# All block scans on VectorE, and new places for the factor chain in a fused attention and expert kernel

**Profiler page.** How to read it: one execution, slowest core, us unless ns; L and a number is a source line. 1 busy time by engine, 2 the same in 40 slices (tenths; PEclk the granted TensorE clock), 3 DMA queues, 4 the chain that set the end, 5 groups by cost and what they waited for, 6 DMA issues and landing times.

```text
span 1343.7 us, 28933 instructions
## 1 busy us (share of the span) xinstructions
PE 1236.3 (92%) x12040; PEld 784.9 (58%) x12040; DVE 831.0 (62%) x1273; ACT 545.0 (41%) x1146; POOL 447.3 (33%) x654
## 2 busy tenths in 40 slices
PE   0476779999999999999999999999999999999999
PEld 0365646656565656666565656666565656666555
DVE  6988667674958657673958667573958565340101
ACT  2434453636363454545363354545363353421100
POOL 1505063543535250713535250714435350000000
PEclk9977789999999999999999999999999999999999
DMA  3941100101010201010010201011010100000000
GB/s 78 227 163 28 41 14 21 35 21 43 2 45 2 65 7 44 12 37 27 2 45 2 66 8 44 11 37 28 2 45 2 57 7 2 10 1 19 1 0 18
DMA packets 55522, 44.32 MB, mean 33 GB/s; under 512 B 39904, under 2 KB 45280, under 8 KB 55392
## 3 DMA queue, kind: packets, MB, share of 16 engines
q1 hardware_dynamic: 51936, 37.76, 11.0%
q10 hardware_dynamic: 3456, 4.72, 1.0%
HBM read 37.75 MB, written 7.08 MB: 33 GB/s over the span
## 4 chain that ended last, share of the span: by engine, by line
PE 71%; ACT 3%; DVE 3%; issue 1%; ACTq 0%; DVEq 0%
PE mo L555 23%; PE mo L569 17%; PE mo L562 12%; PE mo L576 7%; PE sc L647 3%; PE tr L613 2%; PE sc L676 1%; PE sc L653 1%; PE tr L696 1%; PE tr L666 1%; PE sc L640 1%; PE tr L705 1%; ACT MT L829 1%; ACT KT L827 1%; ACT L735 1%
## 5 line engine op out<-in xcount | busy, mean ns | idle before, releaser
L569 PE MATMUL mo<-x2T,w_sb 128*128 128x384 f32 x864 | 299.0, 494 | 0.0
L569 PEld LDWEIGHTS mo<-x2T,w_sb 128*128 128x128 f32 x864 | 157.9, 190 | 97.6 <-DVEq L956 1.3
L555 PE MATMUL mo<-xT,wv_sb 128*128 128x384 f32 x576 | 209.4, 500 | 1.7 <-DVEq L940 1.7
L555 PE MATMUL mo<-xT,wg_sb 128*128 128x384 f32 x576 | 202.6, 488 | 0.2 <-DVE xT L1071 0.2
L562 PE MATMUL mo<-h,wo_sb 128*128 128x384 f32 x576 | 198.8, 490 | 0.0
L555 PEld LDWEIGHTS mo<-xT,wg_sb 128*128 128x128 f32 x576 | 106.7, 190 | 67.9 <-issue 0.6
L562 PEld LDWEIGHTS mo<-h,wo_sb 128*128 128x128 f32 x576 | 104.8, 190 | 63.0 <-issue 1.6
L555 PEld LDWEIGHTS mo<-xT,wv_sb 128*128 128x128 f32 x576 | 103.5, 191 | 59.8 <-DVEq L940 2.3
L845 ACT COPY MK<-KT 96x768 f32<-96x768 f32 x80 | 73.8, 922 | 135.0 <-DVE KT L969 133.6
L979 DVE TENSOR_TENSOR QT<-QT,MB 96x768 f32<-96x768 f32 x96 | 101.6, 1058 | 30.9 <-PE sc L647 15.0
L735 ACT ACTIVATE h<-mo 128x384 f32<-128x384 f32 x96 | 47.1, 490 | 158.1 <-PE mo L555 157.6
(11 more groups left out here) (147 smaller groups left out, 1815.8 us busy)
## 6 DMA issues: line engine op xcount, KB each, us to landing
kn<-in_k_dram SPq DMA_DIRECT2D x16, 288.0 KB, 4.3
qn<-in_q_dram SPq DMA_DIRECT2D x16, 288.0 KB, 4.5
out_dram<-x2T ACTq DMA_DIRECT2D x24, 192.0 KB, 1.9
un<-in_a_re_dram SPq DMA_DIRECT2D x15, 288.0 KB, 3.2
un<-in_a_im_dram SPq DMA_DIRECT2D x15, 288.0 KB, 3.3
w_sb<-in_moe_w_dram SPq DMA_DIRECT2D x3, 1152.0 KB, 13.8
v_turned<-in_v_dram SPq DMA_DIRECT2D x8, 288.0 KB
vc<-in_v_dram SPq DMA_DIRECT2D x32, 72.0 KB, 2.3
```

Of the source, the lines that this page charges most:

```text
L555: last = nc.tensor.matmul(mo[bank][:, 0:TOK], w[:, c, g * P:(g + 1) * P], xT[:, c, :], start=c == 0, stop=c == KM - 1)
L569: last = nc.tensor.matmul(mo[bank][:, 0:TOK], w3_sb[i][:, c, g * P:(g + 1) * P], x2T[:, c, :], start=c == 0, stop=c == KM - 1)
```

**Timings so far.**

- median of 3 runs: 1344.52 us (1343.97 to 1344.58)
- profiled execution: 1345.96 us, span 1343.7 us
- TensorE matmul busy: 1236.3 us (92%)
- VectorE busy: 831.0 us (62%)
- ScalarE busy: 545.0 us (41%)
- GpSimd busy: 447.3 us (33%)
- mean granted TensorE clock: 0.978

**Computes.**

```python
def _attn_ref(q, k, v, a_re, a_im):            # B, H, S, D = 4, 8, 768, 48
    mag = np.sqrt(a_re * a_re + a_im * a_im)
    scale = np.minimum(mag, 0.999) / (mag + 1e-06)
    a_re_n, a_im_n = (a_re * scale, a_im * scale)
    ...
    for t in range(S):
        ar, ai = (a_re_n[:, :, t, :, None], a_im_n[:, :, t, :, None])
        new_re = ar * S_re - ai * S_im
        new_im = ar * S_im + ai * S_re
        kv = np.einsum('bhd,bhe->bhde', k[:, :, t], v[:, :, t])
        S_re, S_im = (new_re + kv, new_im)
        y[:, :, t] = np.einsum('bhd,bhde->bhe', q[:, :, t], S_re)

# x: 3072 tokens of 384
x = (silu(x @ w_gate) * (x @ w_val)) @ w_out                 # 1536 wide
h = np.maximum(np.maximum(x @ w1, x @ w2), x @ w3)           # 768 wide
out = h @ w_out2
```

**Modification.** Three things change. GpSimd no longer runs the normalisation and the scan; VectorE runs them for every slot, as seven more pieces of the list. The pieces of `factors` stand otherwise behind their start `local`: `pre` 5.7 places after it (9.5 before), `c0`, `c1`, `c2` 6.1, 7.2 and 8.3 places after it (9.9, 11.4, 12.9), and the rotations 9.7 (12.95). And the starts move. From the fifth slot on, `local` is 0.3 places after the slot's start (4.6 before), so that `bp` and the scans stand among the transposes `T`, and the phases begin 18 places into the slot ahead of it (22 before). For the factors of slot 3, made during slot 2, `local` is 14.6 (10.8 before), and for those of slot 4 it stays 9.1 places into slot 3.

```diff
-LAST_SCANNED_BY_DVE, LAST_ROTATED_BY_DVE = 2, TOTAL
+LAST_ROTATED_BY_DVE = TOTAL
...
 def factors(local, on_dve):
 
-    steps = [(local, "bp"), (local + 9.5, "pre"), (local + 9.9, "c0"), (local + 11.4, "c1"), (local + 12.9, "c2")]
-    return steps + ([(local + 12.95, "rk"), (local + 13.0, "rq")] if on_dve else [])
+    steps = [(local, "bp"), (local + 0.5, "norm"), *((local + 0.7 + 0.55 * i, ("scan", 2 ** i)) for i in range(6))]
+    steps += [(local + 5.7, "pre"), (local + 6.1, "c0"), (local + 7.2, "c1"), (local + 8.3, "c2")]
+    return steps + ([(local + 9.7, "rk"), (local + 9.75, "rq")] if on_dve else [])
...
         if p == EARLY:
             put(p, [(1.5, "a0"), (1.55, "d0"), (1.6, "d1"), (1.7, "a1"), (3.6, "d2"), (3.7, "d3"), (3.8, "unit"), (4.9, "a2"),
                     (5.0, "d4"), (5.1, "d5")])
-            local = 10.8
+            local = 14.6
         elif p + 1 < TOTAL:
-            first = max(turned + 1.2, start - sum(parts(f) for f in MOE_FILLS[(p + 1) % QUADS]) + 22.0)
+            first = max(turned + 1.5, start - sum(parts(f) for f in MOE_FILLS[(p + 1) % QUADS]) + 18.0)
             put(p, phases(first))
-            local = max(first + 10.6, start + 4.6)
+            local = max(first + 10.0, start + 0.3)
         if p + 1 < TOTAL:
             on_dve = p + 1 <= LAST_ROTATED_BY_DVE
             put(p, [(max(local - 5.5, start + shift + (10.3 if p == EARLY else 6.2)), "d6"), *factors(local, on_dve)])
-            turned = local + (14.5 if on_dve else 16.7)
+            turned = local + 11.0
...
-            def scans(p):
-                pool.wait_ge(tr_drained[tr_at(p - 1, TR_BP)], tr_value(0, p - 1, TR_BP))
-                normalise(nc.gpsimd, link, pool_gate, quad_of(p))
-                d = 1
-                while d < NE:
-                    scan(nc.gpsimd, link, d, quad_of(p))
-                    d *= 2
-
...
             for p in range(1, TOTAL):
                 local_products(p)
-                if p > LAST_SCANNED_BY_DVE:
-                    scans(p)
                 if p > LAST_ROTATED_BY_DVE:
                     turns(p)
```

**Outcome.** Run time went up by 2.6%.

The changed kernel takes 1381.3 us against 1344.55 us: ratio 1.0265, 95% interval 1.0252 to 1.0279, slower. (One of its four executions took 1842 us at a granted clock of 0.66 and is left out.)

The account below looks back on a forecast made before the run. TensorE was taken to bound the kernel, nearly full from the seventh slot on, losing wherever VectorE comes too late for a score step. Sum: 1344.5 - 6.9 + 7 + 6 = about 1350.5 us; predicted 1350, between 1335 and 1367 us.

Parts of the forecast that it names:

- The more probable direction: Whole kernel: slower, chance 0.52, against 0.35 for faster by over 0.2% and 0.13 for within 0.2%.
- The wait for GpSimd in slot 2: Slot 2, transposes of the block products: TensorE's 6.93 us wait for GpSimd's local products vanishes, minus 6.9 us.
- The scans of slots 3 and 4: Scans and normalisation among score steps: 3 to 4 us of new TensorE waits in each slot, plus 7 us.
- The scans of the steady slots: From the fifth slot on, most of VectorE's 8 us a slot falls into idle time among the transposes, costing nothing.
- The moved factors and rotations: Steady slots: application and rotations move to early score steps, where VectorE is already late; 0.5 us a slot, plus 6 us.
- The relief without GpSimd beside VectorE: Early score steps: without GpSimd's scans, a 1.88 us update may near 1 us, giving back about half the moved factors' cost.

**Why the prediction was wrong.**

The forecast was 1350 us, from 1335 to 1367; the time is 1381.3 us. The more probable direction was right, the size was not, because the main cause was missing from the sum. The attention runs in 16 slots, counted from 0; each is a row of transposes, eight score steps and three more transposes of K, and beside it the complex factors of a coming slot are made.

**The main cause is ScalarE, and no term of the forecast spoke of it.** Each slot's factors begin with the phases, which run on ScalarE and VectorE. The change starts them 4 places (units of expert work) earlier, and with them ScalarE's two pairs of logarithm and exponential; the forecast priced only what moved on VectorE and put this at nothing without a reason. The second pair (`a2`) now stands ahead of the copies of the transposed K in ScalarE's in-order queue. ScalarE was busy without a gap from 688.8 us until it began these copies at 697.6 us, while two transposed pieces of K lay in the only two PSUM banks for transposes from 693.8 us on; TensorE waited 2.36 us for the third transpose, and 1.42 us in the slot after. Over the kernel this wait grew from 0.9 to 20.8 us. With `a2` moved just behind the transposes of K it fell to 1.5 us, and the kernel took 1358.8 us: 22.5 of the 36.8 us came back. With only the VectorE piece moved that had gone along in that run, the kernel took 1384 us, and nothing came back.

**What the wait drew behind it.** In one of the ten slots between slots 4 and 14 TensorE's granted clock fell to 0.50, the lower of its two levels (1.2 instead of 2.4 GHz), at the end of the wait of 2.36 us, and the slot took 75.9 us where its like took 74.3 us. In the traces of three other kernels that kept this wait (2.36 or 2.18 us long) the same happened in two, two and three of the ten slots, always at the same place; where the wait was gone, as in the kernel before, it happened in none.

**What made ScalarE's row so long.** In the slots that run beside the gated layer, a gate activation falls between `a1` (the first pair) and `a2` once they stand there, and the function tables are exchanged twice more: 46 table loads in the kernel instead of 36, at 1.28 us each. The Trainium skill, "ScalarE: Activation LUTs", section "What ACT_TABLE_LOAD costs", gives about 1283 ns for the load, which the trace agrees with. It gives 1380 ns of drain beside it, and there the trace differs and decides: the copy ahead of the load at 693.11 us ended at 693.09 us, and the activation behind it began at 694.40 us. The loads lengthen the row but are not the cause by themselves. With `a2` behind K the kernel still has 46 of them, and in the slots without a gate activation the wait was there too (1.42 us).

**The wait for GpSimd in slot 2, forecast to vanish (minus 6.9 us): it did.** TensorE had stood idle for 6.93 us ahead of the two transposes of the block products, because GpSimd's products were not ready, and behind that it ran at a granted clock of 0.50 for some 4 us. Both are gone: from slot 2's first score step to slot 3's the changed kernel without the scan passes takes 68.3 us instead of 76.2 us. A smaller wait of 1.94 us came in at the same transposes one slot later; that slot takes 79.6 us without the scan passes, against 75.5 us before, a cost that the forecast did not have.

**The scans of slots 3 and 4, made in slots 2 and 3, forecast at plus 7 us: about right.** Leaving five of six passes out of the changed kernel made slot 2 3.7 us and slot 3 2.9 us shorter, 6.6 us together. Gain and loss together were forecast at about zero and measured at plus 2.8 us from slot 2's first score step to slot 4's: minus 7.9 and plus 3.7 in slot 2, plus 4.1 and plus 2.9 in slot 3.

**The scans of the steady slots (from slot 4 on), forecast at nothing: right.** With `a2` behind K, ten slots took 763.15 us with the scans and 762.97 us without five of six passes. That holds for these places only: with the scans alone moved to VectorE in the kernel before, at places among the score steps, the kernel took 1372.6 us, 27.2 us more than before.

**The moved factors and rotations, forecast at plus 6 us for 12 slots (there are 11): near, but not all of what came.** With the `a2` wait taken away, ten slots still took 10.1 us more than before (763.15 against 753.05 us), 8.1 us of it idle time of TensorE. In each pair of slots TensorE waits 1.07 us at a score step for the copy of an updated K (5.4 us in the ten slots). Before that update VectorE ran the two rotations, 2.8 us, so this part is the forecast's mechanism. With only the rotations moved 5 places later this wait went, and one of 0.91 us came at the transposes of K; nothing was saved (1382.3 us). Another 2.5 us, 0.50 us in each pair, is a wait for the last update of K, and by the trace it is not the factors': three VectorE instructions of the phases, which wait for ScalarE's first piece, now stand just ahead of that update. So it is the same missing term again, on VectorE. No run moved these alone, and for the last 2 us or so no cause is shown.

**The relief without GpSimd beside VectorE, forecast to give back half: it is real, and the 10.1 us are what remains after it.** The 96 updates of K took 965 ns each on average instead of 1093, and 964 ns with the scans alone moved off GpSimd. The Trainium skill, "GPSIMD Engine Reference", section "Key points", says that GpSimd shares its SBUF interfaces with VectorE and contends with instructions that have two SBUF inputs; the trace agrees, as an update of Q that took 1.88 us while GpSimd scanned takes 0.96 us now.

The account, by the runs: plus 2.1 us up to slot 4, plus 22.5 us for `a2`, plus 10.1 us for the rest of the ten steady slots, plus 1.2 us behind them: 35.9 us, the growth of the span.

**What to carry to other kernels.**

When a list of pieces moves in a shared order, go through every engine that has a part in it, not only the one that the change is about: here the piece that cost most ran on an engine that is 40% busy. What has to be checked is what now stands ahead of a copy out of PSUM in that engine's queue, because with only two banks in turn its delay becomes TensorE's. And the price of a piece is that of its place: the same scans were free among the transposes of ten slots, cost 6.6 us (five of six passes) in two slots where they stood among score steps, and 27 us where they stood so in all.

**What the runs showed of the hardware.**

A scan pass that took GpSimd about 2.6 us (medians of its three instructions 1161, 950 and 449 ns) takes VectorE about 1.1 us (606, 262 and 256 ns). Taking all passes off GpSimd made VectorE's own large updates 12% faster (1093 to 965 ns). For 242 us of GpSimd's work VectorE ran 90 us of normalisation and scan, and with its faster instructions was busy only 43 us more.

At an idle stretch of 2.36 us TensorE's granted clock sometimes fell from 1.00 to 0.50 for about 3 us, and a slot of 74 to 75 us became 1.6 us longer; in other slots with the same wait it stayed at 1.00. Behind the 6.93 us in slot 2 of the kernel before it stood at 0.50 from 194 to 198 us.
